# Splitting q in compact form and placing it by DMA: a fused attention and two-MLP kernel on one core

## The chip, the core and the metric

The kernel runs on one NeuronCore of a Trainium2 chip. The core has a matrix engine (TensorE, PE in the profile; its weight loads are PEld), VectorE (DVE), ScalarE (ACT), GpSimd (POOL) and SyncE (SP), which here only issues DMAs, and 16 DMA engines. SBUF is the working memory of 128 partitions, PSUM holds what PE writes. Each engine takes its own instructions in order and meets the others at semaphores. The metric is the time of one execution on the device in microseconds; lower is better.

## What is computed

A linear attention with decay per head, then two MLP layers on its output:

```python
# q, k, v: (4, 8, 768, 64) float32
gamma = 1.0 - 2.0 ** (-5.0 - np.arange(H))
for t in range(S):
    state = gamma * state + outer(k[:, :, t], v[:, :, t])
    y[:, :, t] = scale * (q[:, :, t] @ state)
x = y as (3072 tokens, 512)
h = x @ w_in                       # 512 -> 1024
solu = h * softmax(h)
x = layer_norm(solu) * g_ln @ w_out
h = x @ w2_in                      # 512 -> 2048
out = (h * cos(h)) @ w2_out
```

## The kernel before

Every product is made to near float32 precision out of three matmuls in a shorter format (F32R): a matrix a is split into a high part, a_h, which is a copy of a in F32R, and a low part, a_l = a - a_h. Then a b is taken as a_h b_h + a_l b_h + a_h b_l (`products`, L304 to L313; the matmuls show as L308, L310, L311). Each split costs a copy, mostly on ACT, and a subtraction, on DVE or POOL.

The first half, to about 460 us, holds the attention and the first MLP layer. It runs over 24 tiles of 128 tokens: 4 batches (b) of 6 tiles. Batch 0 stands unrolled (`head`), batches 1 to 3 are a loop (`body`), and a `tail` finishes. The second half, `superblock`, is the second MLP layer, over blocks of 768 tokens.

The order of the work on every engine is written out by hand in STEP (L85): a list of step names, each with how many tiles it lies behind. In iteration n the step ("SC", 1) works on tile n - 1, and so on; every engine walks the same list and does its share of each step. The steps that matter here, in their order within an iteration:

- PK, PV (tile n): ACT copies k_h and v_h; POOL multiplies q by its decay (L934) and k by its own (L943) in place in `raw`, and subtracts k_l and v_l (L927).
- SC (n - 1): PE makes the scores of q and k (from q_h, q_l, k_h, k_l); DVE masks them into p_m (L1056), ACT copies p_h (L738). PL: DVE subtracts p_l (L1063).
- T0, T1 (n - 3): PE transposes, ACT copies z_h (L771), DVE subtracts z_l (L1140). L1a, L1b (n - 2): PE multiplies x by w1_in; DVE takes the maximum nmax (L1107), ACT the exponential (L765).
- WS, WH, WD, WE: the weights of the second MLP layer are prepared in 20 units: POOL makes four sums (L987), ACT and DVE split them (w_out, L786 and L1151; wo_out, L789 and L1156), SP loads and stores them. 16 units lie beside the tiles.
- O0, O1 (n - 1): PE makes the attention's output in two halves out of p, v, the state and q; ACT copies x_h (L747), DVE subtracts x_l (L1087).
- PQ, PN (n): the splits of q and of the decayed k (n_h, n_l).
- L2a, L2b (n - 3): PE multiplies z by w1_out. SQ (n - 2): ACT squares for the variance (L780). CEN: DVE centres (L1127) and works out the scale (L1131, L1135), POOL raises it to the power -1/2 (L963). POOL's next instructions are those of PK of the next iteration.

q has a block form. Two heads share the 128 partitions: head 2p in partitions 0 to 63, head 2p + 1 in 64 to 127. For the scores of both heads in one matmul the kernel wants them side by side with zeros in the other half: q_h and q_l are [128, 2, 4, 2, 128] (parity of the tile, pair of heads, half a, token), of which partitions 64 a to 64 a + 63 are filled in half a, and the rest is zero from a memset at the start (L1018). Before the change step PQ fills these places directly: ACT with two copies of 64 partitions (L729), and for the low part POOL subtracts in partitions 0 to 63 (L953, shown as L927) and DVE in 64 to 127 (L1047). In the first two tiles of all (`by_dve`, FIRST = 2) DVE makes both. PE's step SC waits for both low parts (semaphores q_lo). SP's `load_next` (L381) waits for n_lo and for DVE's q_lo before it loads tile t + 2 over the same `raw`; behind it in SP's queue follow `store_yt` and, in the next iteration, `swap_unit` with the stores and loads of the weight units (L423).

Of the kernel before, what the change touches and what calls it, by code (L numbers as in the profile page):

```python
# [23 lines left out]
ALU = mybir.AluOpType  # L24
# [62 lines left out]
        ("L2a", 3), ("O1", 1), ("YT", 4), ("SL", 1), ("SQ", 2), ("L2b", 3), ("CEN", 2), ("WH", 0),  # L87
# [4 lines left out]
def build(nc, qT, kT, kn, vn, consts, w1_in, w1_out, g_ln, w2_in, w2_out, y_scratch, w2_split,  # L92
          w2o_split, out):
    ctx = ExitStack()
    with ctx:
# [15 lines left out]
        with ExitStack() as one:  # L111
# [31 lines left out]
            mhalf = sb1("mhalf", [128, 1])  # L143
        with ExitStack() as two:
            def sb2(name, shape, dt=F32):
                return two.enter_context(nc.sbuf_tensor(name, shape, dt))


            w_raw = sb2("w_raw", [128, 8, 128])
            w_out = sb2("w_out", [128, 7, 2, 128], F32R)  # L150
            wo_raw = sb2("wo_raw", [128, DM])
            wo_out = sb2("wo_out", [128, 2, DM], F32R)
# [43 lines left out]
        q_lo = [sem("q_lo_a"), sem("q_lo_b")]  # L196
        qk_done = sem("qk_done")
# [132 lines left out]

        def unit_wait(eng, s, b, u, per=1):

            wait(eng, s, b, u, per_batch=PER_BATCH, per=per, i=per - 1)
# [28 lines left out]
        def _(sp):  # L362
# [18 lines left out]
            def load_next(t, par):  # L381

                sp.wait_ge(n_lo, t + 1)
                sp.wait_ge(q_lo[1], t + 1)
                load_tile(t + 2, par)
# [29 lines left out]
            load_next(1, 1)  # L415
            load_next(2, 0)
            load_next(3, 1)
# [25 lines left out]
            def tile(b, n):  # L443
                swap_unit(b, n)
                t = b * TILES + n
                if not isinstance(t, int) or t + 2 < NT:
                    load_next(t, n % 2)
                store_yt(t - LAG)
# [74 lines left out]
        def _(pe):  # L523
            def step(name, t, b):
                par = t % 2
                if name == "SC":

                    wait(pe, k_lo, b, t)
                    for s in q_lo:
                        wait(pe, s, b, t)  # L530
# [181 lines left out]
        def _(act):  # L712

            act.sem_inc(o_stored, 16)

            def step(name, t, b):
# [8 lines left out]
                elif name == "PQ":  # L725
                    wait(act, q_sc, b, t)
                    for a in range(2):
                        r = slice(64 * a, 64 * a + 64)
                        m = act.copy(q_h[r, par, :, a, :], raw[r, par, 0, :].rearrange(  # L729
                            "p (c t) -> p c t", c=PAIRS))  # L730
                    m.then_inc(q_hi, 1)
# [58 lines left out]
                elif name == "YC":  # L790
                    y_hi(0, t)
                elif name == "P":
                    slot(0, 0, t, True)

# [128 lines left out]
        def _(pool):  # L923
# [5 lines left out]
            def step(name, t, b):  # L929
# [20 lines left out]
                elif name == "PQ" and not by_dve(t, b):  # L950
                    wait(pool, q_hi, b, t)
                    wait(pool, q_lo[0], b, t - 1)
                    subtract(q_l[0:64, par, :, 0, :], raw[0:64, par, 0, :].rearrange(  # L953
                        "p (c t) -> p c t", c=PAIRS), q_h[0:64, par, :, 0, :])\
                        .then_inc(q_lo[0], 1)
# [33 lines left out]
            def y_sums(i):  # L989

                pool.wait_ge(ld_y, i * 16 + 16)
                pool.wait_ge(q_lo[1], NT)
# [20 lines left out]
        def _(dve):  # L1013
# [9 lines left out]
            def step(name, t, b):  # L1023
# [17 lines left out]
                elif name == "PQ":  # L1041
                    wait(dve, q_hi, b, t)
                    if by_dve(t, b):
                        dve.tensor_tensor(q_l[0:64, par, :, 0, :], raw[0:64, par, 0, :].rearrange(
                            "p (c t) -> p c t", c=PAIRS), q_h[0:64, par, :, 0, :].bitcast(F32),
                            ALU.subtract).then_inc(q_lo[0], 1)
# [298 lines left out]
```

## Time and profile before

| | |
|---|---|
| median of 3 runs | 975.4 us (975.04 to 975.67) |
| the profiled execution | 976.69 us |
| its span, first to last instruction | 974.9 us |
| PE clock granted, mean share of full speed | 0.988 |
| DVE, ACT and POOL busy, whole span | 733.6, 560.3, 265.6 us |

The profile is of one execution. A busy time is the time in which an engine ran instructions of its own; waiting at semaphores and issuing DMAs don't count. The busy shares differ between the halves: DVE shows eight or nine tenths in nearly all slices of the first half and five to seven in the second, and POOL, busy for some 12 us in each tile of the first half, does little in the second. So what bounds a tile has to be read from the first half alone: from the windows, the waits and the timeline of single tiles there.

### The profile page before, as it was taken

Reading aid. Unit: us, or ns where it says so; the run is one execution under the profiler, and the core shown is the slowest. Engines: PE = TensorE matmul, PEld = TensorE weight load, DVE = VectorE, ACT = ScalarE, POOL = GpSimd, SP = SyncE. Lnnn points to the kernel's source line nnn. Section 1 sums busy time; section 2 is a strip of 40 time slices with the busy share of each in tenths; the row PEclk is TensorE's granted clock in tenths of the full one; section 3 lists DMA queues with packets and bytes.
Section 4 is the critical chain, followed back from the end, with each engine's and each line's share of the span. In section 5 each row is a group of like instructions: output and inputs, shape, how many; then the busy total and the mean of one; then the engine's idle time right before and its main releaser. Section 6 shows DMA issues by size and latency. Waiting matters only on the chain.

```text
span 974.9 us, 14709 instructions
## 1 busy us (share of the span) xinstructions
PE 937.3 (96%) x4992; PEld 829.7 (85%) x4992; DVE 733.6 (75%) x1054; ACT 560.3 (57%) x922; POOL 265.6 (27%) x260
## 2 busy tenths in 40 slices
PE   3899999999999999999799999999999999999998
PEld 3688888888888888887699999999999999999997
DVE  7989899988999899987455677556676656766564
ACT  5656556647656656645454666455665546655463
POOL 2455576566575675642000000000000000000000
PEclk8799999999999999999999999999999999999999
DMA  7413464534563454435596534554445634364401
GB/s 272 152 65 114 141 206 135 186 137 134 190 213 114 151 194 134 164 117 173 194 333 228 161 111 129 184 174 117 124 116 181 188 113 118 112 190 118 119 11 65
DMA packets 106520, 148.18 MB, mean 152 GB/s; under 512 B 7408, under 2 KB 77040, under 8 KB 106480
## 3 DMA queue, kind: packets, MB, share of 16 engines
q1 hardware_dynamic: 106480, 147.69, 47.0%
q8 instruction: 20, 0.33, 0.1%
q14 instruction: 20, 0.16, 0.0%
HBM read 112.01 MB, written 35.65 MB: 151 GB/s over the span
## 4 chain that ended last, share of the span: by engine, by line
PE 67%; DVE 20%; issue 7%; ACT 4%; DMA 1%; DVEq 0%; POOL 0%; SPq 0%; ACTq 0%; POOLq 0%
PE bank L308 22%; PE bank L310 22%; PE bank L311 22%; DVE p_l L1063 3%; DVE z_l L1140 3%; DVE nmax L1107 3%; DVE p_m L1056 2%; DVE wo_out L1156 2%; ACT z_h L771 1%; DVE q_l L1047 1%; DVE work L1113 1%; DVE x_l L1087 1%; DVE s_l L1080 1%; PE bank L617 1%; DVE work L1148 1%
## 5 line engine op out<-in xcount | busy, mean ns | idle before, releaser
L308 PE MATMUL bank<-yc_h,ring 128*128 128x384 f32 x448 | 151.7, 339 | 5.9 <-ACT e L870 2.5
L310 PE MATMUL bank<-yc_l,ring 128*128 128x384 f32 x448 | 151.7, 339 | 0.0
L311 PE MATMUL bank<-yc_h,ring 128*128 128x384 f32 x448 | 151.3, 338 | 0.0
L1183 DVE SCALAR_TENSOR_TENSOR gg<-turns,c 128x768 f32<-128x768 int32 x64 | 61.0, 953 | 65.3 <-ACT turns L814 65.3
L987 POOL TENSOR_TENSOR y_raw<-y_raw,t 128x768 f32<-128x768 f32 x4 | 7.4, 1855 | 366.5 <-DVE yc_l L1165 366.5
L814 ACT ACTIVATE turns<-c 128x768 int32<-128x768 f32 x64 | 54.1, 846 | 80.0 <-DVE c L1253 77.2
L820 ACT ACTIVATE gg<-gg 128x768 f32<-128x768 f32 x64 | 54.1, 846 | 79.9 <-DVE gg L1190 79.8
L308 PEld LDWEIGHTS bank<-yc_h,ring 128*128 128x128 f32 x448 | 84.3, 188 | 14.8 <-issue 7.5
L310 PEld LDWEIGHTS bank<-yc_l,ring 128*128 128x128 f32 x448 | 84.4, 188 | 7.1
L308 PE MATMUL bank<-w1o_h,z_h 128*128 128x512 f32 x192 | 79.3, 413 | 6.9 <-DVE z_l L1140 6.9
L311 PEld LDWEIGHTS bank<-yc_h,ring 128*128 128x128 f32 x448 | 84.4, 188 | 0.0
L765 ACT ACTIVATE work<-bank,nmax 128x1024 f32<-128x1024 f32 x24 | 26.8, 1117 | 100.1 <-DVE nmax L1107 100.1
L308 PE MATMUL bank<-w1i_h,x_h 128*128 128x512 f32 x192 | 79.2, 413 | 3.0 <-DVE x_l L1087 2.0
L311 PE MATMUL bank<-w1i_h,x_l 128*128 128x512 f32 x192 | 76.2, 397 | 0.0
L310 PE MATMUL bank<-w1i_l,x_h 128*128 128x512 f32 x192 | 76.1, 396 | 0.0
L311 PE MATMUL bank<-w1o_h,z_l 128*128 128x512 f32 x192 | 75.6, 394 | 0.0
L310 PE MATMUL bank<-w2o,glo_h 128*128 128x512 f32 x192 | 75.3, 392 | 0.0
L310 PE MATMUL bank<-w1o_l,z_h 128*128 128x512 f32 x192 | 75.3, 392 | 0.0
L311 PE MATMUL bank<-w2o,glo_l 128*128 128x512 f32 x192 | 75.2, 392 | 0.0
L308 PE MATMUL bank<-w2o,glo_h 128*128 128x512 f32 x192 | 75.1, 391 | 0.0
L310 PE MATMUL bank<-w2o,ghi_h 128*128 128x512 f32 x192 | 74.9, 390 | 0.0
L311 PE MATMUL bank<-w2o,ghi_l 128*128 128x512 f32 x192 | 74.8, 390 | 0.0
(129 smaller groups left out, 2537.4 us busy)
## 6 DMA issues: line engine op xcount, KB each, us to landing
ring<-w_split SPq DMA_DIRECT2D x224, 256.0 KB, 2.8
w_split<-w_out SPq DMA_DIRECT2D x16, 896.0 KB, 4.8
w2o_split<-wo_out SPq DMA_DIRECT2D x16, 512.0 KB, 4.3
w2o<-w2o_split SPq DMA_DIRECT2D x8, 1024.0 KB, 7.8
raw<-kT SPq DMA_DIRECT2D x24, 256.0 KB, 2.6
raw<-qT SPq DMA_DIRECT2D x24, 256.0 KB, 3.0
raw<-kn SPq DMA_DIRECT2D x24, 256.0 KB, 3.7
raw<-vn SPq DMA_DIRECT2D x24, 256.0 KB, 4.7
```

The source lines that it names most:

```text
L308: eng.matmul(dst, ah, bh, start=first and i == 0, stop=False, skip_group_check=read_between)
L310: eng.matmul(dst, ah, bl, start=False, stop=False, skip_group_check=read_between)
L311: m = eng.matmul(dst, al, bh, start=False, stop=last_one and i == n - 1, skip_group_check=read_between)
L765: act.activation(e_b, ps_h[:, :, :].rearrange("p a n -> p (a n)"), ACT.Exp, bias=nmax[:, par:par + 1], accum_out=esum[:, par:par + 1]).the ...
L814: act.activation(turns[:, r, :], flat(c_32[:, r, :, :]), ACT.Copy, scale=INV_2PI)\
L820: act.activation(gg[:, r, :], gg[:, r, :], ACT.Sin, scale=0.5)\
L1056: dve.tensor_tensor(two_pairs(p_m[:, g, :]), two_pairs(ps_p[:, g, :]), mask[:, 4 * g:4 * g + 4, :].rearrange("p (j a) t -> p j a t", j=2), ...
L1063: dve.tensor_tensor(p_l[:, g, :], p_m[:, g, :], p_h[:, g, :].bitcast(F32), ALU.subtract).then_inc(pl_done, 1)
L1107: dve.tensor_reduce(nmax[:, par:par + 1], ps_h[:, :, :], AX.XY, ALU.max, negate=True).then_inc(nm_done, 1)
L1140: dve.tensor_tensor(z_l[:, 4 * g:4 * g + 4, :].rearrange("p k t -> p (k t)"), ps_t[:, :], z_h[:, 4 * g:4 * g + 4, :].rearrange("p k t -> p ...
L1156: dve.tensor_tensor(wo_out[:, 1, :], wo_raw[:, :], wo_out[:, 0, :].bitcast(F32), ALU.subtract).then_inc(wo_lo, 1)
L1183: dve.scalar_tensor_tensor(gg[:, r, :], turns[:, r, :], -TWO_PI_HI, flat(c_32[:, r, :, :]), ALU.mult, ALU.add)\
```

## The change

From tile 2 on, q is split in compact form. ACT copies all 128 partitions of q at once into a new tensor q_c; POOL subtracts all 128 at once, in place in `raw`. A new step QD, behind O1 in STEP, then has ACT issue four DMAs within SBUF: two put the high part from q_c into the two halves of q_h, and, after POOL's subtraction, two put the low part from `raw` into q_l. Each moves 64 partitions by 4 runs of 128 floats. DVE has no part in q any more but in tiles 0 and 1. PE's scores wait for the four DMAs (`q_placed`, semaphores q_put), and so do SP's load of tile t + 2, ACT's next copy into q_c (for the tile before) and POOL's use of the memory in the second half.

```diff
-        ("L2a", 3), ("O1", 1), ("YT", 4), ("SL", 1), ...
+        ("L2a", 3), ("O1", 1), ("QD", 0), ("YT", 4), ("SL", 1), ...
...
+            q_c = sb1("q_c", [128, 512], F32R)
...
+        def q_placed(eng, t, b):
+            if isinstance(b, int) and b == 0 and t < FIRST:
+                if t >= 0:
+                    eng.wait_ge(q_lo[0], t + 1)
+                    eng.wait_ge(q_lo[1], t + 1)
+            else:
+                eng.wait_ge(q_put[t % 2], b * (64 * TILES // 2) + 64 * (t // 2 + 1))
...
-            def load_next(t, par):
+            def load_next(b, n):
+                t = b * TILES + n
+                q_placed(sp, n, b)
                 sp.wait_ge(n_lo, t + 1)
-                sp.wait_ge(q_lo[1], t + 1)
-                load_tile(t + 2, par)
+                load_tile(t + 2, n % 2)
...
                 if name == "SC":
                     wait(pe, k_lo, b, t)
-                    for s in q_lo:
-                        wait(pe, s, b, t)
+                    q_placed(pe, t, b)
...
                 elif name == "PQ":
                     wait(act, q_sc, b, t)
-                    for a in range(2):
-                        r = slice(64 * a, 64 * a + 64)
-                        m = act.copy(q_h[r, par, :, a, :], raw[r, par, 0, :].rearrange(
-                            "p (c t) -> p c t", c=PAIRS))
-                    m.then_inc(q_hi, 1)
+                    if by_dve(t, b):
...
+                        return
+                    q_placed(act, t - 1, b)
+                    act.copy(q_c[:, :], raw[:, par, 0, :]).then_inc(q_hi, 1)
+                elif name == "QD" and not by_dve(t, b):
+                    wait(act, q_hi, b, t)
+                    place(q_h, par, q_c[:, :])
+                    wait(act, q_cl, b, t - FIRST)
+                    place(q_l, par, raw[:, par, 0, :])
...
+            def place(dst, par, src):
+                for a in range(2):
+                    r = slice(64 * a, 64 * a + 64)
+                    act.dma_start(dst[r, par, :, a, :].bitcast(F32),
+                                  src[r, :].bitcast(F32).rearrange("p (c t) -> p c t", c=PAIRS))\
+                        .then_inc(q_put[par], 16)
...
                 elif name == "PQ" and not by_dve(t, b):
                     wait(pool, q_hi, b, t)
-                    wait(pool, q_lo[0], b, t - 1)
-                    subtract(q_l[0:64, par, :, 0, :], raw[0:64, par, 0, :].rearrange(
-                        "p (c t) -> p c t", c=PAIRS), q_h[0:64, par, :, 0, :])\
-                        .then_inc(q_lo[0], 1)
+                    wait(pool, q_cl, b, t - FIRST - 1)
+                    subtract(raw[:, par, 0, :].bitcast(F32R), raw[:, par, 0, :], q_c[:, :])\
+                        .then_inc(q_cl, 1)
...
-                elif name == "PQ":
+                elif name == "PQ" and by_dve(t, b):
                     wait(dve, q_hi, b, t)
...
```

## Rows read from the trace of the kernel before

**Rows 1.** The page, part 1: busy time, share of the span, instructions.

```profile
PE 937.3 (96%) x4992; PEld 829.7 (85%) x4992; DVE 733.6 (75%) x1054; ACT 560.3 (57%) x922; POOL 265.6 (27%) x260
```

**Rows 2.** Windows: stretch, length, PE PEld DVE ACT POOL busy, clock, DMA share, GB/s.

```profile
46.40:429.10 382.70, 374.56 (x2193) 324.44 (x2192) 348.76 (x554) 231.08 (x426) 234.82 (x232) 1.00 0.44 148
```

**Rows 3.** Waits from 46.4 to 429.1: waiter <- releaser: us, times, longest.

```profile
PEld bank L308 <- DVE z_l L1140: 14.0, 20, 1.2
...
PEld bank L308 <- DVE x_l L1087: 2.1, 4, 0.6
...
PE bank L308 <- DVE p_l L1063: 1.4, 2, 0.8
```

**Rows 4.** Timeline of PE: start, us, line, operation, [idle before <- releaser].

```profile
312.37 0.39 PE L311 MATMUL bank<-w1o_h,z_l 128*128 128x512 f32 x1
313.00 0.50 PE L308 MATMUL bank<-w1o_h,z_h 128*128 128x512 f32 x1 [0.24 <-DVE z_l L1140]
313.34 0.40 PE L310 MATMUL bank<-w1o_l,z_h 128*128 128x512 f32 x1
313.57 0.40 PE L311 MATMUL bank<-w1o_h,z_l 128*128 128x512 f32 x1
```

**Rows 5.** Timeline of DVE, 302 to 319 us.

```profile
302.67 1.08 DVE L1151 TENSOR_TENSOR w_out<-w_raw,w_out 128x896 fp32r<-128x896 f32 x1
...
306.75 2.62 DVE L1063 TENSOR_TENSOR p_l<-p_m,p_h 128x512 fp32r<-128x512 f32 x2
...
312.26 0.69 DVE L1140 TENSOR_TENSOR z_l<-bank,z_h 128x512 fp32r<-128x512 f32 x1 [0.72 <-ACT z_h L771]
...
315.30 2.52 DVE L1047 TENSOR_TENSOR q_l<-raw,q_h 64x512 fp32r<-64x512 f32 x1
317.85 0.86 DVE L1087 TENSOR_TENSOR x_l<-bank,x_h 64x256 fp32r<-64x256 f32 x2
```

**Rows 6.** DVE's q_l, all: ns min/median/max, first and last start.

```profile
L1047 DVE TENSOR_TENSOR q_l<-raw,q_h x24: 690/2516/2522, 9.4 to 424.0; 64x512 fp32r<-64x512 f32 x24
```

**Rows 7.** Timeline of POOL, 302 to 318 us.

```profile
302.83 1.33 POOL L963 TENSOR_TENSOR scl<-scl,mhalf 128x1 f32<-128x1 f32 x1 [4.00 <-DVE scl L1135]
...
308.79 1.74 POOL L927 TENSOR_TENSOR v_l<-raw,v_h 128x512 fp32r<-128x512 f32 x1
...
315.99 1.28 POOL L927 TENSOR_TENSOR n_l<-raw,n_h 128x512 fp32r<-128x512 f32 x1
```

**Rows 8.** Timeline of ACT, 300 to 317 us.

```profile
300.32 0.94 ACT L786 CAST w_out<-w_raw 128x896 fp32r<-128x896 f32 x1
...
304.38 1.22 ACT L738 CAST p_h<-p_m 128x512 fp32r<-128x512 f32 x2 [1.57 <-DVE p_m L1056]
...
316.13 0.75 ACT L747 CAST x_h<-bank 64x256 fp32r<-64x256 f32 x2 [0.84 <-PE bank L311]
```

**Rows 9.** Timeline of all engines in the start-up, 39.5 to 43.7 us.

```profile
39.59 1.78 DVE L1047 TENSOR_TENSOR q_l<-raw,q_h 64x512 fp32r<-64x512 f32 x1
...
43.64 0.80 PE L308 MATMUL bank<-w1i_h,x_h 128*128 128x512 f32 x1 [1.36 <-DVE x_l L1087]
```

**Rows 10.** Timeline of SP's queue: start and length of DMA issues.

```profile
300.05 0.38 SPq L365 DMA_DIRECT2D raw<-qT  x1
300.53 0.38 SPq L367 DMA_DIRECT2D raw<-kn  x1
```

**Rows 11.** Chain that ended last, 212 to 214.5 us; ACTq is ACT's sequencer, L281 a wait.

```profile
212.54 0.64 ACT p_h L738 x2
...
213.23 0.04 ACTq L281
```

**Rows 12.** Timeline of the weight loads: the first one of SC of a tile.

```profile
320.25 0.19 PEld L308 LDWEIGHTS bank<-q_h,k_h 128*128 128x128 f32 x1
```

**Rows 13.** The page, part 6: DMA issues, KB each, median us to landing.

```profile
raw<-kT SPq DMA_DIRECT2D x24, 256.0 KB, 2.6
```

**Rows 14.** SP's stores of y (L389), all 24: us from issue to landing.

```profile
DMA to landing us min/median/max: 2.3/4.8/8.0
```

More of the change, by code:

```diff
@@ L86 @@
         ("DL", 1), ("T1", 3), ("WS", 0), ("O0", 1), ("SH", 1), ("U", 2), ("PQ", 0), ("PN", 0),
-        ("L2a", 3), ("O1", 1), ("YT", 4), ("SL", 1), ("SQ", 2), ("L2b", 3), ("CEN", 2), ("WH", 0),
+        ("L2a", 3), ("O1", 1), ("QD", 0), ("YT", 4), ("SL", 1), ("SQ", 2), ("L2b", 3), ("CEN", 2), ("WH", 0),
         ("WD", 0)]
@@ L196, in build @@
         q_lo = [sem("q_lo_a"), sem("q_lo_b")]
+        q_cl = sem("q_cl")
+        q_put = [sem("q_put0"), sem("q_put1")]
         qk_done = sem("qk_done")
@@ L414, in _ @@
                 load_w1(u)
-            load_next(1, 1)
-            load_next(2, 0)
-            load_next(3, 1)
+            load_next(0, 1)
+            load_next(0, 2)
+            load_next(0, 3)
             def pick(x, b, u):
@@ L446, in tile @@
                 if not isinstance(t, int) or t + 2 < NT:
-                    load_next(t, n % 2)
+                    load_next(b, n)
                 store_yt(t - LAG)
@@ L714, in _ @@
             act.sem_inc(o_stored, 16)
+            for s in q_put:
+                act.sem_inc(s, 64 * FIRST // 2)
             def step(name, t, b):
@@ L726, in step @@
                     wait(act, q_sc, b, t)
-                    for a in range(2):
-                        r = slice(64 * a, 64 * a + 64)
-                        m = act.copy(q_h[r, par, :, a, :], raw[r, par, 0, :].rearrange(
-                            "p (c t) -> p c t", c=PAIRS))
-                    m.then_inc(q_hi, 1)
+                    if by_dve(t, b):
+                        for a in range(2):
+                            r = slice(64 * a, 64 * a + 64)
+                            m = act.copy(q_h[r, par, :, a, :], raw[r, par, 0, :].rearrange(
+                                "p (c t) -> p c t", c=PAIRS))
+                        m.then_inc(q_hi, 1)
+                        return
[6 more added lines that the diff above has]
+                    place(q_l, par, raw[:, par, 0, :])
                 elif name == "PN":
@@ L793, in step @@
                     slot(0, 0, t, True)
+            def place(dst, par, src):
+                for a in range(2):
+                    r = slice(64 * a, 64 * a + 64)
+                    act.dma_start(dst[r, par, :, a, :].bitcast(F32),
+                                  src[r, :].bitcast(F32).rearrange("p (c t) -> p c t", c=PAIRS))\
+                        .then_inc(q_put[par], 16)
             def y_hi(i, p):
@@ L991, in y_sums @@
                 pool.wait_ge(ld_y, i * 16 + 16)
-                pool.wait_ge(q_lo[1], NT)
+                for s in q_put:
+                    pool.wait_ge(s, 64 * NT // 2)
                 pool.wait_ge(n_lo, NT)
@@ L1040, in step @@
                         .then_inc(n_lo, 1)
-                elif name == "PQ":
+                elif name == "PQ" and by_dve(t, b):
                     wait(dve, q_hi, b, t)
[L1043 to L1046, printed above, removed]
+                    dve.tensor_tensor(q_l[0:64, par, :, 0, :], raw[0:64, par, 0, :].rearrange(
+                        "p (c t) -> p c t", c=PAIRS), q_h[0:64, par, :, 0, :].bitcast(F32),
+                        ALU.subtract).then_inc(q_lo[0], 1)
                     dve.tensor_tensor(q_l[64:128, par, :, 1, :], raw[64:128, par, 0, :].rearrange(
```

## The prediction, made before the changed kernel was run

> **What bounds the kernel now.** I read the page first: matmuls cover 96% of the span [rows 1]. The change touches only the first half, 24 tiles of 128 tokens. For it I took the windows view: in the 382.70 us from 46.40 to 429.10, which hold 21 tiles (18.2 us each), PE is busy 374.56 us, DVE 348.76, ACT 231.08 and POOL 234.82 [rows 2]. So PE sets the pace and DVE stands right behind it, at 91%. What a relief of DVE can give is only what PE still waits for, and the waits view lists that for the same stretch: the weight loads wait 14.0 us in 20 places for z_l and 2.1 us in 4 for x_l, and PE 1.4 us in 2 for p_l [rows 3]. A weight load runs ahead of its matmul, so its wait is not all lost. The timeline of one such place tells the loss: matmuls that start 0.23 apart elsewhere (313.34 and 313.57) start at 312.37, 313.00 and 313.34 [rows 4], so 0.63 + 0.34 - 2 x 0.23 = 0.51 us are lost there. The wait there is of the mean length (14.0 / 20 = 0.70), so twenty are about 10.2 us; x_l at the same ratio is 1.5, and with p_l's 1.4 some 13 us is all that the loop can return.
>
> Why is z_l late? The second z_l, at 312.26, waits for ACT's z_h, which stands behind the softmax exponential on ACT; that waits for nmax on DVE, and nmax follows p_l, whose two subtractions take 2.62 us [rows 5]. Alone two of 128x512 would take about 1.4 (a q_l subtraction took 0.69 at its shortest, [rows 6]). The excess is POOL: its v_l runs from 308.79 to 310.53 [rows 7] behind other work of its own, and DVE, with both inputs in SBUF, gets in only between POOL's instructions. The same is plain for q_l itself: DVE starts it at 315.30, POOL's n_l ends at 317.27, DVE ends at 317.82 [rows 5, 7].
>
> **What the change removes.** Per tile from tile 2 on: DVE's q_l subtraction (median 2.52 us, [rows 6]; 22 of the 24) and one of ACT's two copies of q. POOL's subtraction grows from 64 to 128 partitions; n_l has that shape and takes 1.28 [rows 7], so this costs nothing. The ACT copy saves its time before a wait: ACT is idle 0.84 us for PE before x_h [rows 8], so on ACT it is worth nothing.
>
> On DVE the next instruction after q_l is x_l at 317.85 [rows 5]. Its input x_h runs from 316.13 to 316.88 [rows 8], so x_l can start at 316.9, 0.95 us earlier; not 2.5, because PE's O1 is late next. Behind x_l stand the copy of y, s_l, the centring and two scl instructions, the last of which releases POOL (302.83 for the tile before, where POOL's first instruction then took 1.33 beside DVE's w_out, [rows 7]). POOL's row of q, k, n and v work begins some 0.8 to 1.0 us earlier, so v_l, p_l and nmax end earlier, and z_l comes some 0.6 us earlier. PE loses 0.51, so the wait just goes. With 0.1 to spare it won't go everywhere: I take three quarters of 10.2, 7.7 us. With x_l 1.5 and half of p_l, 0.7, that is 9.9.
>
> The start-up has one place more. There PE idles 1.36 us for x_l, which stands on DVE behind q_l (1.78 us from 39.59) and the split of a weight [rows 9]: 1.4.
>
> **What the change adds.** (a) Four DMAs issued by ACT behind x_h of O1. This trace has no ACT issue; SP's are the nearest, 0.48 apart [rows 10]. From below nearly nothing bounds it (0.05), from above I put 0.6; I take 0.45, near SP's, 1.8 us for four. (b) Where they start. ACT's sequencer runs ahead of its arithmetic: a later wait of it was over at 213.27, when the two p_h copies that began at 212.54 (1.22 for two, [rows 8]) ran until 213.76 [rows 11]. So the first issue comes about 0.1 us after x_h starts, the issues lie beside x_h for 0.65, and the square behind them is about 1.1 us late, not 1.8. Behind the square on ACT stand the y scaling, the w_out cast at 300.32, k_h, v_h, and p_h at 304.38 with 1.57 idle before it [rows 8]. So p_h has cover for 1.1 and not for 1.8 (then it is 0.2 late). The cast would end at 301.25 + 1.1 = 302.35, and DVE's w_out starts at 302.67 [rows 5], in time too.
>
> (c) The landing, on which it turns. PE's scores (SC) now wait for all four DMAs. Their first weight load is at 320.25 [rows 12], x_h of the same tile at 316.13 [rows 8]; between them lies PE work alone, so these 4.12 us are fixed. The last issue starts at 0.1 + 3 x 0.45 = 1.45. A load of 256 KB lands in 2.6 us in the median [rows 13], a store of 256 KB, in the same runs of 512 bytes, in 2.3 at its shortest and 4.8 in the median, behind the loads [rows 14]. The DMA engines move 148 / 0.44 = 336 GB/s at full share [rows 2], so 128 KB are 0.39 us and 256 KB 0.78: 2.3 - 0.4 = 1.9 is the lower bound, 4.8 the upper. I take 2.3, near the undisturbed rows, as little else is in the queues then: the loads that stood there now wait for these very DMAs. Sum 3.75, in time by 0.4; for tiles where it isn't I put 1.0 us in all.
>
> (d) SP's load of raw for tile t+2 now waits for that landing instead of for q_l: some 2 us later than now (q at 300.05, [rows 10]). It is needed a whole tile later, 18 us off. Behind it on SP stand the y store, then the w_out store and the next weight load. These waited for DVE's w_out (over at 303.75, [rows 5]) anyway, so the weight load slips by about 0.5 us, and POOL's four small sums that need it lie about 2 us ahead of POOL's next q: nothing. (e) ACT waits for POOL's compact q_l, which POOL starts as soon as q is copied and which takes 1.3 us: over before x_h starts, nothing. The waits for the tile before (q_c free, POOL's tail) are long met.
>
> The profiled execution took 976.69 us, 1.8 around a span of 974.9, and is 1.3 above the median. Sum: -9.9 - 1.4 + 1.0 = -10.3; the extra waits with their register work on ACT and POOL, some 0.02 to 0.04 us each, I put at 0.4: -9.9. On the median of 975.4 that is 965.5.
>
> **The rivals.** 1. Slower: the placed q lands too late. PE then waits at SC in all 22 tiles. It decides where the last landing is later than 4.12 us after x_h starts, and the gain is gone where it is 0.5 us later than that. If the issues wait for x_h to end (0.75), come 0.48 apart and land in 2.6, it is 4.8, 0.67 late: 15 us lost against 11 gained, 979. If transfers between 64 partitions run at half the rate, the last one takes 0.39 longer itself and each of the three before it holds it up by 0.78 - 0.45 = 0.33: 3.75 + 1.4 = 5.15, 1.0 late, 22 us against 11, 986. For it: the margin is 0.4 us, and no row here has a DMA within SBUF or of 64 partitions. Against: the nearest rows give 3.75. Chance 0.27, likeliest 984. The Trainium skill (SBUF — State Buffer, "Door 1: The DMA port swizzle") says that 64 partitions reach 8 of the 16 ports, 196 GB/s at 1 MiB, and (same page, "Can I just issue two DMAs to hit both halves?") that a second DMA for the other half hardly helps. By it the four would move their 512 KB in some 2.7 us, an estimate, and this rival would hold; no row of this trace shows it either way.
>
> 2. Slower: ACT is late. If an issue costs 0.6 and none lies beside x_h, the w_out cast is 2.4 us late, DVE's w_out meets POOL's next instruction, and p_m, p_h and z_l come 0.5 to 1 us late: 16 tiles with a weight unit x 0.6 = 9.6, less the 3 us of start-up and x_l: 982. Against it are [rows 11]. Chance 0.08.
>
> 3. The relief doesn't reach PE. POOL starts earlier, but p_l meets another of its instructions and z_l stays where it is. Left are start-up and x_l, 1.4 + 1.5, less 1.0 for waits: 973.5. For it: p_m, at the head of the chain to z_l, follows PE's scores, which do not move. Chance 0.15.
>
> **How the numbers follow.** The forecast has 0.50, its own range 960 (all 13 and 1.4 returned, and rounding) to 971. The rivals have 0.27, 0.08 and 0.15. About 2 us (0.2%) is what a measurement of this kernel can tell from no change: half of rival 3 lies within, and the near misses of rival 1. Faster 0.58, same 0.13, slower 0.29. For eight in ten the range is 959 to 984: it leaves out the worse half of rival 1 and little else.
>
> **What would show it.** In the changed kernel: no q_l on DVE after tile 1; ACT issues 0.45 apart, the first within 0.2 us of x_h; landings near 2.3; no idle time of the weight load before SC (if it waits for a DMA, rival 1); the weight loads' wait for z_l down from 14.0 to under 5 us (unchanged, rival 3); p_h no later behind p_m (else rival 2); the p_l pair down from 2.62 toward 2. I am wrong first of all if the landing takes 2.8 us or more.

## The result and the profile after

The changed kernel took 1000.4 us in the median of four runs (994.8 to 1002.95), the kernel before on the same chip 975.5: a ratio of 1.024 with a 95% interval from 1.0191 to 1.0288. It is slower by 24.9 us, well outside the forecast range of 959 to 984. The profiled execution took 1000.49 us around a span of 998.7; before it was 976.69 around 974.9, so 23.8 us are to be found in the two traces.

Part 1 of the page of the changed kernel (answers to [rows 1]):

```profile
PE 946.3 (95%) x4992; PEld 831.2 (83%) x4992; DVE 687.4 (69%) x1032; ACT 544.1 (54%) x900; POOL 253.2 (25%) x260
```

The columns are busy time, share of the span and instructions. DVE lost 46.2 us of work (733.6 before) and ACT 16.2 (560.3), as intended. The work is gone and the time is longer, so only waits can tell more. The waits view of the changed kernel from 46.4 to 445 us (waiter <- releaser: us, times, longest; it answers to [rows 3], which listed z_l 14.0 in 20 and p_l 1.4 in 2):

```profile
ACT work L803 <- issue: 39.0, 20, 2.1
...
DVE w_out L1181 <- ACT w_out L809: 16.1, 16, 1.0
PEld bank L311 <- DVE p_l L1093: 15.8, 16, 1.0
PE bank L311 <- DVE p_l L1093: 12.2, 17, 0.8
...
PEld bank L311 <- DVE z_l L1170: 6.2, 7, 1.2
PEld bank L606 <- DVE z_l L1170: 5.9, 16, 2.8
PEld bank L311 <- DMA q_l<-raw: 5.1, 12, 0.8
PEld bank L311 <- issue: 4.3, 11, 0.8
```

Three things stand here. The wait that the change was to remove has gone from 14.0 in 20 places to 6.2 in 7, at the matmuls that [rows 3] showed. The wait that I feared most, for the landing, is there and is small: 5.1 in 12, with 4.3 in 11 more put down to "issue" at the same place. And there is a new family of waits that come 16 times, once for each tile with a unit of weights: DVE for ACT's w_out, PE for DVE's p_l, PE's transposes (L606) for z_l.

How the time is spread. The first matmul of SC marks a tile; I cut both traces there, at tiles 3 and 22 (windows view; the columns are those of [rows 2]). The first row is the changed kernel, the second the kernel before:

```profile
66.38:428.72 362.34, 345.68 (x1980) 292.81 (x1981) 271.69 (x481) 197.21 (x371) 203.84 (x217) 1.00 0.55 179
```

```profile
64.47:410.68 346.21, 338.33 (x1982) 292.66 (x1980) 315.40 (x500) 211.08 (x389) 216.16 (x216) 1.00 0.47 157
```

Nineteen tiles cost 362.34 instead of 346.21 us: 16.1, or 0.85 each in the mean. They don't lose alike. The four tiles without a weight unit change by -0.6 to +0.7. Of those with one most lose 0.9 to 1.1 and one 1.4; the first tile of batches 1 to 3 loses 1.6 (18.7 instead of 17.1) and the second 0.7 (19.4 instead of 18.7). The rest of the 23.8: up to SC of tile 2 the changed kernel is 2.45 ahead (43.92 against 46.37); tile 2 takes 22.46 instead of 18.09, 4.4 lost; the last tile 2.9 more, and the way from there to the end another 2.9. -2.45 + 4.4 + 16.1 + 2.9 + 2.9 = 23.8.

**One tile of the changed kernel.** Timeline of ACT, and of its sequencer (ACTq), from 309 to 319 us:

```profile
309.37 0.36 ACT L770 CAST x_h<-bank 64x256 fp32r<-64x256 f32 x1 [1.59 <-PE bank L314]
309.38 0.60 ACTq L822 DMA_DIRECT2D q_h<-q_c  x1
...
310.01 0.64 ACTq L822 DMA_DIRECT2D q_h<-q_c  x1
310.69 1.32 ACTq L822 DMA_DIRECT2D q_l<-raw  x2
312.05 1.15 ACT L803 ACTIVATE work<-work,nmu 128x1024 f32<-128x1024 f32 x1 [1.94 <-issue]
...
313.91 0.93 ACT L809 CAST w_out<-w_raw 128x896 fp32r<-128x896 f32 x1
...
317.58 1.22 ACT L761 CAST p_h<-p_m 128x512 fp32r<-128x512 f32 x2 [1.18 <-DVE p_m L1086]
```

The four issues fill 309.38 to 312.01 almost without a gap, 0.60 to 0.66 each. ACT's arithmetic is done with x_h at 310.12 and stands still for 1.94 us, until the square begins at 312.05. Before it began 0.02 after x_h.

DVE from 314.8 on, and PE's first matmul of O0:

```profile
314.87 2.08 DVE L1181 TENSOR_TENSOR w_out<-w_raw,w_out 128x896 fp32r<-128x896 f32 x1 [1.01 <-ACT w_out L809]
316.87 1.28 DVE L1086 TENSOR_TENSOR p_m<-bank,cst 128x512 f32<-128x512 f32 x2
...
319.32 0.69 DVE L1170 TENSOR_TENSOR z_l<-bank,z_h 128x512 fp32r<-128x512 f32 x1 [0.57 <-ACT z_h L794]
319.92 2.10 DVE L1093 TENSOR_TENSOR p_l<-p_m,p_h 128x512 fp32r<-128x512 f32 x2
```

```profile
321.48 0.39 PE L311 MATMUL bank<-p_h,v_h 128*128 128x256 f32 x1 [0.76 <-DVE p_l L1093]
```

And POOL:

```profile
314.71 1.29 POOL L965 TENSOR_TENSOR raw<-raw,cst 128x512 f32<-128x512 f32 x1
```

DVE has nothing to do from 313.86 to 314.87: w_out is next in its order, and its input comes from ACT's late cast. When it arrives, POOL has begun its multiplication of q (314.71), and DVE's w_out takes 2.08 instead of the 1.08 of [rows 5]. w_out ends 0.95 behind the end of POOL's multiplication (316.95 and 316.00), nearly its own length alone. So p_m begins at 316.87, 3.05 after the first weight load of SC at 313.82; before it began 1.63 after it (303.67 and 302.04). Of the 1.42 between these, w_out's later start is 0.42 (1.05 behind SC's first weight load and not 0.63) and its longer run 1.0: the meeting costs more than the lateness that brings it about. ACT's p_h, z_h, DVE's z_l and p_l follow it one behind the other, and PE stands at the end of the row: its weight load waits 0.21 us at the transposes, and PE 0.76 at O0. A full tile with a weight unit, one that isn't near the start of a batch, takes 19.4 instead of 18.45 us.

### The profile page after: what moved, and what is told of

Same layout as the page of the kernel before. It is cut to its first block, busy times and chain, and to the rows that moved or that the text cites. A ratio compares the mean times of both kernels' runs of the same rounds, so it can differ in the third digit from the quotient of the medians.

```text
span 998.7 us, 14765 instructions
## 1 busy us (share of the span) xinstructions
PE 946.3 (95%) x4992; PEld 831.2 (83%) x4992; DVE 687.4 (69%) x1032; ACT 544.1 (54%) x900; POOL 253.2 (25%) x260
## 4 chain that ended last, share of the span: by engine, by line
PE 67%; DVE 11%; issue 9%; ACT 8%; ACTq 4%; DMA 1%; DVEq 0%; POOL 0%; SPq 0%; POOLq 0%
PE bank L311 23%; PE bank L314 22%; PE bank L313 22%; DVE p_l L1093 4%; ACTq L822 4%; DVE p_m L1086 3%; ACT z_h L794 1%; ACT w_out L809 1%; ACT p_h L761 1%; DVE nmax L1137 1%; DVE z_l L1170 1%; ACT x_h L770 1%; ACT work L803 0%; DMA raw<-qT 0%; ACT work L788 0%
```

## The experiments

The theory I took to the chip (**the cover**): the issues hold up ACT's arithmetic by 2 us, longer than the work behind it can bear; the lateness reaches PE by way of w_out and p_m. Its rivals: **the landing** (PE waits for the placed q), and **no relief** (taking q_l from DVE is worth nothing, so that any cost shows in full). Where a kernel leaves something out, its expectation says so.

**1. Relief alone.** The kernel before without DVE's half of the subtraction after tile 1.

```diff
-                elif name == "PQ":
+                elif name == "PQ" and by_dve(t, b):
...
-                    for s in q_lo:
-                        wait(pe, s, b, t)
+                    wait(pe, q_lo[0], b, t)
...
```

In tiles 0 and 1, where DVE makes both halves, this kernel also makes them in the other order. From tile 2 on it leaves half of the low part with old values.

> The kernel before, without DVE's q_l subtraction after tile 1 (partitions 64 to 127 of the low part keep old values), no DMAs added: what the relief alone is worth. Theory A (the relief reaches PE through an earlier POOL row, as the prediction had it; the loss of the changed kernel comes from ACT's issues): 963 to 967 us, the weight loads' wait for z_l down from 14.0 us to under 5. Rival R (the relief does not reach PE): 971 to 975, that wait unchanged.

Measured: 969.25 us, ratio 0.9925 (0.9907 to 0.9944). There is relief, 6.3 us of it, but the time lies 2 us above the range of theory A, and the weight loads' wait for z_l is 6.3 us in 6 places and not under 5. In this trace a full tile takes 17.89 us against 18.45, and PE has no wait for z_l in it any more; the nineteen tiles from 3 on gain 7.6 us. What the forecast counted and didn't come is elsewhere. In the first two rounds of STEP in a batch a weight load still waits 1.16 to 1.23 for z_l (0.33 in one of the six). And tile 2, in the start-up, takes 20.6 instead of 18.1: PE stands 1.20 for z_l at its transposes, and from 54 to 56 us the granted clock is 0.50.

**2. Issues alone.** The kernel before with four DMAs of the same shape, issued by ACT at the same place, that move the mask into a spare tensor and that nobody waits for.

```diff
+                elif name == "QD" and not by_dve(t, b):
...
+                    for half in range(2):
+                        for a in range(2):
+                            r = slice(64 * a, 64 * a + 64)
+                            act.dma_start(dump[r, :, (a + half) % 2, :],
+                                          cst[r, MASK0:MASK0 + 512].rearrange(
+                                              "p (c t) -> p c t", c=PAIRS)).then_inc(dumped, 16)
```

> The kernel before, with four DMAs of 64 partitions by 4 runs of 128 floats added on ACT behind O1, from the constants into a tensor that nobody reads; only ACT's next four wait for them. The cost of issuing alone, with no landing that anyone waits for and no relief. Theory A (four issues of 0.65 us hold up ACT's square and the w_out cast, DVE's w_out meets POOL, p_m is late): 990 to 1000 us. Theory B (PE's wait at SC for the landing is the loss): 975 to 978. Theory C (DMA traffic delays the weight units): 978 to 985.

Measured: 995.75 us, ratio 1.0208 (1.0186 to 1.0231): 20.2 us slower. No data of this kernel depends on these DMAs, so there is no landing that PE waits for. What is left is the issuing and the traffic (theory C); experiment 3 moves as many bytes without the loss, so the loss is that of issuing. The waits view (46.4 to 429 us) shows the same family as the changed kernel:

```profile
ACT work L792 <- issue: 40.4, 20, 2.4
PEld bank L310 <- DVE z_l L1152: 18.8, 18, 1.2
...
PEld bank L310 <- DVE p_l L1075: 9.0, 12, 1.0
DVE w_out L1163 <- ACT w_out L798: 7.8, 12, 1.0
```

The path is the same and the meeting another: here DVE stands 0.49 us for w_out, w_out takes 1.09, and it is p_l, beside POOL's v_l, that is long, 3.27 instead of 2.62.

**3. Another issuer.** The changed kernel, with the four DMAs issued by SP ahead of its load of tile t + 2.

```diff
-                elif name == "QD" and not by_dve(t, b):
-                    wait(act, q_hi, b, t)
-                    place(q_h, par, q_c[:, :])
...
+            def place_q(b, n):
+                if not by_dve(n, b):
+                    wait(sp, q_hi, b, n)
+                    place(q_h, n % 2, q_c[:, :])
+                    wait(sp, q_cl, b, n - FIRST)
+                    place(q_l, n % 2, raw[:, n % 2, 0, :])
```

> The changed kernel with the same four DMAs per tile issued by SP ahead of its load of tile t+2, none by ACT. Theory A: as the relief alone, 963 to 970 us; ACT's square starts right behind x_h, the last placed part lands over 1 us ahead of SC. Theory B: PE still waits at SC, 995 or more. Theory C (more traffic and SP's loads, which still come behind the landing): 985 to 1000.

Measured: 967.1 us, ratio 0.9910 (0.9892 to 0.9928). That is within theory A's range. 33 us lie between this kernel and the changed one, and they differ in who issues, and thereby when. SP's queue, and ACT beside it:

```profile
305.30 1.27 SPq L397 DMA_DIRECT2D q_h<-q_c  x2
306.68 1.26 SPq L397 DMA_DIRECT2D q_l<-raw  x2
```

```profile
307.78 0.74 ACT L784 CAST x_h<-bank 64x256 fp32r<-64x256 f32 x2 [1.98 <-PE bank L314]
308.55 1.15 ACT L817 ACTIVATE work<-work,nmu 128x1024 f32<-128x1024 f32 x1
```

An issue takes SP as long as it took ACT, 1.27 for two. But nothing of SP's is due, the square follows x_h at once, and the first issue starts when q_c is there, 2.5 us ahead of x_h, so that the landing is out of question too. A full tile takes 17.89 us, as in experiment 1, and tile 2 takes 19.1: there PE stands 1.19 at the same transposes, and the granted clock stays at 1.00.

**4. w_out behind p_m.** The changed kernel, with DVE's w_out moved in STEP from the end of an iteration to behind SC of the next.

```diff
-STEP = [..., ("SC", 1), ("WE", 1), ..., ("CEN", 2), ("WH", 0), ("WD", 0)]
+STEP = [..., ("SC", 1), ("WD", 1), ("WE", 1), ..., ("CEN", 2), ("WH", 0)]
```

> The changed kernel with DVE's subtraction of w_out moved behind p_m (step WD of tile n - 1 right after SC). Theory A: its meeting with POOL's multiplication no longer delays p_m, so 16 tiles get some 0.9 us back: 983 to 988 us. Theory B or C: p_m is not what is late for PE, 998 to 1002.

Measured: 996.97 us, ratio 1.0219 (1.0188 to 1.025). That is 3.4 us less than the changed kernel, which lies within the spread of the two (994.8 to 1002.95 and 995.75 to 1000.65), so a gain isn't shown. It is in any case not the bulk of the loss: a miss for theory A, and by its time nearer to theories B and C. DVE's timeline tells why:

```profile
311.51 1.41 DVE L1085 TENSOR_TENSOR p_m<-bank,cst 128x512 f32<-128x512 f32 x2 [0.97 <-PE bank L313]
312.83 2.08 DVE L1180 TENSOR_TENSOR w_out<-w_raw,w_out 128x896 fp32r<-128x896 f32 x1
314.83 1.53 DVE L1185 TENSOR_TENSOR wo_out<-wo_raw,wo_out 128x512 fp32r<-128x512 f32 x1
```

p_m is on time now. But w_out still lies beside POOL's row of instructions, takes 2.08, and wo_out 1.53; both now stand between p_m and z_l, so z_l (316.28) and p_l (316.88) are late instead of p_m. The long w_out was moved and not avoided. So this run doesn't speak against the cover, and it doesn't show it either; whether it matters when w_out's input comes, experiment 6 has to tell.

**5. SP issues, and ACT issues idle ones as well.** The kernel of experiment 3 with the four idle DMAs of experiment 2.

```diff
+                elif name == "QD" and not by_dve(t, b):
+                    for half in range(2):
+                        for a in range(2):
+                            act.dma_start(dump[r, :, (a + half) % 2, :], cst[r, MASK0:MASK0 + 512]...)
```

> q placed by DMAs from SP as in e_sp, and four idle DMAs of the same shape issued by ACT where the changed kernel issues its own; only ACT's next four wait for them. It has the changed kernel's issues on ACT without its late landing. Theory A alone (issues on ACT carry the whole loss): 996 to 1002 us. Theory A with B (the issues carry most, PE's wait at SC for the landing some 0.2 to 0.35 us a tile): 989 to 995.

Measured: 1010.84 us, ratio 1.0348 (1.0331 to 1.0366), against 967.1 without the idle ones. That ACT's issues are enough to undo the gain is plain; that it is 43.7 us, twice what they cost in experiment 2, was not expected. A part of it is TensorE's clock. Windows view, 2 us each (clock in the third column from the end):

```profile
312.00:314.00 2.00, 1.83 (x9) 1.83 (x10) 2.00 (x4) 0.11 (x1) 1.29 (x3) 0.61 1.03 413
314.00:316.00 2.00, 2.00 (x9) 1.75 (x8) 1.28 (x5) 1.99 (x5) 0.46 (x1) 0.54 0.02 6
```

PE waits 0.52 us for z_l and 0.75 for p_l around 311, and then the granted clock stands near 0.5, the lower of its two levels, until about 316. Six of its tiles with a unit last 21.1 to 21.8 us; those without a fall last 19.5. The time of this run therefore doesn't tell the landing from the issues, and I draw no size from it. Single tiles do tell something: full tiles with a unit and without a fall last 19.45 to 19.64 us, as in the changed kernel (19.35 to 19.56), though no q lands late here.

**6. ACT's casts ahead of O1.** The changed kernel with WH, ACT's casts of w_out and wo_out, moved in STEP from the end to behind PN, so that they are done before the issues.

```diff
-... ("PQ", 0), ("PN", 0), ("L2a", 3), ("O1", 1), ("QD", 0), ..., ("CEN", 2), ("WH", 0),
+... ("PQ", 0), ("PN", 0), ("WH", 0), ("L2a", 3), ("O1", 1), ("QD", 0), ..., ("CEN", 2),
```

> The changed kernel with ACT's casts of w_out and wo_out (step WH) moved ahead of O1, into the 1.6 us in which ACT waits for PE. The four issues still hold up ACT's square by 2 us. Theory A1 (within A, the late w_out cast is what delays p_m, through DVE's w_out and its meeting with POOL): DVE's w_out has no idle time before it, p_m follows SC at once, 978 to 986 us. Theory A2 (the late square and what follows it, scl and POOL's row, delay PE): 993 to 1002.

Measured: 975.8 us, ratio 1.000 (0.998 to 1.0021): 24.6 us less than the changed kernel, by a move of two casts, and 2 us better than theory A1 had it. Its waits (46.4 to 429 us):

```profile
ACT work L803 <- issue: 38.2, 21, 1.9
...
PEld bank L311 <- issue: 5.2, 12, 1.0
PEld bank L311 <- DMA q_l<-raw: 4.9, 12, 0.8
```

ACT still stands for 38.2 us behind its issues, and it matters little. DVE's wait for w_out is gone and that for p_l is down to 0.2 in one place. DVE's w_out:

```profile
299.79 1.08 DVE L1181 TENSOR_TENSOR w_out<-w_raw,w_out 128x896 fp32r<-128x896 f32 x1
300.88 1.41 DVE L1086 TENSOR_TENSOR p_m<-bank,cst 128x512 f32<-128x512 f32 x2
```

Undisturbed, 1.08 long, and p_m begins 1.02 after SC's first weight load at 299.86. What is left is the wait at SC, for the landing: a full tile takes 18.04 to 18.17 us here and 17.89 in experiment 3, 0.2 us more, and the nineteen tiles 4.2 us more. The other 4.4 us between the two traces (spans 973.3 and 964.7) lie in tile 2 (2.1), the last tile (1.4) and the start. In tile 2 PE stands 1.19 at its transposes as in experiment 3, but here the granted clock falls to 0.51.

**7. The same casts moved in the kernel before.** The control for experiment 6: the same edit, without compact q and without DMAs.

```diff
-... ("PN", 0), ("L2a", 3), ("O1", 1), ..., ("CEN", 2), ("WH", 0),
+... ("PN", 0), ("WH", 0), ("L2a", 3), ("O1", 1), ..., ("CEN", 2),
```

> The kernel before with nothing changed but the casts WH of ACT (w_out, wo_out) ahead of O1. It tells whether the 24.6 us that this move gave the changed kernel answer to the issues or would be had without them. Theory A (they answer to the issues; the cast of w_out ends at 301.25 here, 1.4 ahead of DVE's w_out): 974 to 977, no change. Rival B (an earlier w_out of DVE is worth something by itself): 967 to 972.

Measured: 976.8 us, ratio 1.0008 (0.9999 to 1.0016). Without issues the place of the casts is worth nothing in the kernel before, and experiment 11 says the same of the kernel with compact q; the 24.6 us answer to the issues.

**8. The high part's DMAs ahead of O1.** The changed kernel, with the two DMAs of q_h in a step QH ahead of O1 and only those of q_l behind it.

```diff
-... ("L2a", 3), ("O1", 1), ("QD", 0), ...
+... ("L2a", 3), ("QH", 0), ("O1", 1), ("QD", 0), ...
```

> The changed kernel with the two DMAs of the high part issued ahead of O1, where ACT waits 1.6 us for PE, and the two of the low part behind it as before. Two issues of 0.65 us are then in idle time, the last landing comes 0.65 + 2.4 us after x_h begins, 1 us ahead of SC, and the square is late by 0.6 us instead of 2. Theory A: 967 to 974 us, no wait at SC. If two issues cost what four do: over 985.

Measured: 968.9 us, ratio 0.992 (0.9903 to 0.9937). ACT and its sequencer:

```profile
290.90 1.27 ACTq L823 DMA_DIRECT2D q_h<-q_c  x2
293.24 0.37 ACT L771 CAST x_h<-bank 64x256 fp32r<-64x256 f32 x1 [1.85 <-PE bank L314]
293.25 0.60 ACTq L823 DMA_DIRECT2D q_l<-raw  x1
...
294.56 1.16 ACT L804 ACTIVATE work<-work,nmu 128x1024 f32<-128x1024 f32 x1 [0.58 <-issue]
```

The same engine, the same four issues, 31.5 us less. Two of them lie where ACT waits for PE anyway, the square is 0.58 late and not 1.94, and PE's waits for a landing are gone. So 31.5 us are not the price of the issues alone; experiment 6, which keeps the late landing, tells how much of them goes with it.

**9. Two idle issues.** Experiment 2 with two DMAs for four: in proportion, or with a threshold?

```diff
-                    for half in range(2):
+                    for half in range(1):
```

> The kernel before with two idle DMAs of 64 partitions by 4 x 512 bytes issued by ACT behind O1, where four gave 995.75. Two issues of 0.63 hold ACT up by 1.3, less the 0.6 that lie beside x_h: the w_out cast ends 0.7 later, at 302.0, still ahead of DVE's w_out at 302.67. Theory A (a threshold: the issues cost nothing until the cast is behind DVE's turn): 974.5 to 979. Rival B (the cost is in proportion to the issues): half of 20.3, 985.5, 983 to 988.

Measured: 979.6 us, ratio 1.0035 (1.0024 to 1.0046): 3.9 us slower, where four cost 20.2. It is 0.6 above the range that I had given the threshold, and far from half of 20.2. The square is 0.65 late here; full tiles keep their 18.45 us, and 2.8 us come from three tiles, one in each of batches 1 to 3, that last 18.06 instead of 17.14 and have a wait for z_l that wasn't there. So the cost of an issue isn't a price by the piece: two lie mostly under cover, the next two cost 16 us. The threshold isn't quite free, though: 3.9 us are clear of the noise.

**10. GpSimd makes both halves, without DMAs.** The kernel before, in which POOL subtracts both halves of q_l.

```diff
-                    subtract(q_l[0:64, par, :, 0, :], raw[0:64, par, 0, :].rearrange(
-                        "p (c t) -> p c t", c=PAIRS), q_h[0:64, par, :, 0, :])\
-                        .then_inc(q_lo[0], 1)
+                    for a in range(2):
+                        r = slice(64 * a, 64 * a + 64)
+                        subtract(q_l[r, par, :, a, :], raw[r, par, 0, :].rearrange(
+                            "p (c t) -> p c t", c=PAIRS), q_h[r, par, :, a, :])\
+                            .then_inc(q_lo[a], 1)
...
```

> The kernel before, in which GpSimd subtracts both halves of q_l itself from tile 2 on (two subtractions of 64 partitions in place, 1.29 each) and no DMA is issued. DVE is relieved as in the changed kernel, ACT keeps its two copies of q. Theory A (the gain is DVE's relief and nothing needs the compact form): POOL's n_l ends at 318.5 instead of 317.3 and POOL's next instruction comes at 321, so POOL has cover: 968 to 971, the time of the kernel with half of the low part left out. Rival B (x_l of DVE, which could start at 316.9, meets the second subtraction and n_l of POOL and is no earlier than before, so that z_l stays late): 974 to 978, with z_l waits near 14 us in 20 places.

Measured: 970.9 us, ratio 0.9951 (0.9939 to 0.9964). POOL:

```profile
328.13 2.65 POOL L927 TENSOR_TENSOR q_l<-raw,q_h 64x512 fp32r<-64x512 f32 x2 [3.13 <-ACT q_h L729]
```

Two subtractions take 2.65 us, 1.35 more than one, and POOL is still idle 3.13 before them and 1.4 behind n_l. More than half of the best kernel's gain is to be had with no DMA at all; compact form and DMAs add 3.8 us to it (967.1).

**11. Both remedies.** Experiment 3 with the casts ahead of O1.

```diff
-... ("PN", 0), ("L2a", 3), ("O1", 1), ..., ("CEN", 2), ("WH", 0),
+... ("PN", 0), ("WH", 0), ("L2a", 3), ("O1", 1), ..., ("CEN", 2),
```

> The changed kernel with SP issuing the four DMAs and with the casts WH of ACT (w_out, wo_out) ahead of O1. Theory A (with ACT's stream free of issues w_out of DVE is met by nothing any more, so the casts' place is worth nothing): 965.5 to 968.5, as with SP alone. Rival B (the meeting of w_out of DVE with GpSimd's scl still holds up p_m in part; an earlier cast takes it away, as it took away more than the loss when ACT issued): 960 to 965.

Measured: 967.0 us, ratio 0.9907 (0.9893 to 0.9921), the same as experiment 3 to 0.2 us. Once ACT issues nothing, there is nothing for the move to mend. The two remedies work on one cause.

**12. What makes an issue long.** A single profiled run: the kernel before with four idle DMAs of four shapes behind O1: all 128 partitions by one run of 2 KB, 64 by 2 KB, 128 by 4 x 512 bytes, 64 by 4 x 512 bytes.

```diff
+                    act.dma_start(dump[:, 0, :], cst[:, m0:m0 + 512])
+                    act.dma_start(dump[r, 1, :], cst[r, m0:m0 + 512])
+                    act.dma_start(dump[:, 2:4, :]..., runs)
+                    act.dma_start(dump[r, 2:4, :]..., runs[r, :, :])
```

> The kernel before with four idle DMAs of different shapes on ACT per tile, from constants to a tensor that nobody reads: 128 partitions x 1 run of 2 KB; 64 x 1 run of 2 KB; 128 x 4 runs of 512 bytes; 64 x 4 runs of 512 bytes. What makes an issue take 0.65 us instead of SP's 0.38? If ACT's sequencer is slower: all four 0.6. If the runs count: the first two 0.38, the others 0.6 or more. If 64 partitions count: the second and fourth 0.6. If SBUF at both ends counts: all four 0.6, which one more shape has to tell from the first case. No time is expected to matter.

Measured: 996.35 us, near experiment 2. The lines of the four issues (ns, min/median/max):

```profile
L741 ACTq DMA_DIRECT2D dump<-cst x22: 508/509/553, 38.7 to 444.6; - x22
L742 ACTq DMA_DIRECT2D dump<-cst x22: 613/624/1117, 39.3 to 445.1; - x22
L743 ACTq DMA_DIRECT2D dump<-cst x22: 640/642/674, 39.9 to 445.9; - x22
L745 ACTq DMA_DIRECT2D dump<-cst x22: 674/688/699, 40.6 to 446.6; - x22
```

The plainest shape takes 0.51, where SP's loads of `raw` took 0.38 [rows 10] and its y store, in runs of 512 bytes over 128 partitions, 0.41. Neither the runs nor the 64 partitions double anything. All four have SBUF at both ends, and SP's loads and stores don't. The issuer alone doesn't explain it: SP took 0.61 to 0.62 in the median for the DMAs of experiment 3, as long as ACT nearly. But the order of the four was never changed, and in the changed kernel, where the shapes are equal, the first took 0.60 and the fourth 0.65; so how much of the rise from 0.51 to 0.69 is the shape's and how much the place's in the row stays open, as does what in "SBUF at both ends" costs the time.

## Why the prediction was wrong

**The bound and the relief: right in kind, too large in size.** PE waited for z_l behind DVE, and in full tiles that wait went; in all it fell from 14.0 in 20 to 6.2 in 7, where I had said under 5. The p_l pair fell from 2.62 to 2.10. The sum of relief and start-up was 11.3 us (10.3 with 1.0 for the landing against it). Taken alone (experiment 1) it was 6.3, so that term was too large for that kernel: the tiles from 3 on gave 8.1 of the 9.9, the start-up 1.2 of its 1.4 at first, and then tile 2 took 2.5 us more, with the clock at 0.50, which no term had. With SP issuing, the span fell by 10.2 us (964.7 against 974.9) and the median by 8.5.

**(a) The issue: the step that failed.** I took 0.45 from SP's loads and gave 0.6 as the upper bound. Measured: a median of 0.628 and 0.643 for q_h and q_l, 0.65 apart, so four are 2.63 us and not 1.8; both medians exceed even my upper bound. Against 1.8 in the sum that is 0.83 us more a tile. The nearest rows were loads from another memory, and the bound above them was no bound: I had no row for it and set it close to the value that I liked. The lines of the two in the changed kernel:

```profile
L822 ACTq DMA_DIRECT2D q_h<-q_c x44: 597/628/1186, 39.2 to 443.9; - x44
L822 ACTq DMA_DIRECT2D q_l<-raw x44: 627/643/773, 40.6 to 445.8; - x44
```

**(b) Where they start: right**, 0.01 us after x_h; 0.7 of them lie beside it, as said. With 2.63 the square is 1.94 late instead of 1.1.

**(b) The cover behind the square: the step that turned a small error into the loss.** I had put the end of the w_out cast at 302.35 against DVE's start at 302.67, a margin of 0.32 for a lateness of 1.1, with an issue time that I knew to 0.15 at best, times four. With 1.94 the cast would be 0.5 late by that account. It ends 1.0 us after DVE is ready for it, because DVE, relieved of q_l, is there 0.6 earlier in the tile: 0.04 behind SC's first weight load (313.86 and 313.82), where it was 0.63 behind (302.67 and 302.04). The relief itself ate into the cover, and my sum had no such term. I compared only against p_h's idle time and wrote rival 2 off for [rows 11]; these told when the first issue starts, and nothing of how long four take. Rival 2 was the right mechanism in every link (cast late, DVE's w_out meets POOL, p_m, p_h and z_l late, 16 tiles), and I gave it 0.08. Its condition, that no issue lies beside x_h, did not even hold. Its size was 0.6 a tile and 982 us; a tile with a unit lost 0.7 to 1.6, most of them 0.9 to 1.1, and the relief isn't left whole, since PE now waits for p_l and its weight loads at the transposes. I had looked for the loss at the landing, and it came by the other way.

**(c) The landing: right in kind, 0.7 off in size.** The landing itself was forecast at 2.3 and took 2.4:

```profile
DMA to landing us min/median/max: 2.4/2.4/4.2
```

The fourth starts at 1.98 and not 1.45 behind x_h, and lands 4.41 behind it (313.78 and 309.37), where 4.12 was what PE leaves. In experiment 6, where little else holds PE up, that is 0.2 us a tile, 4.2 in nineteen, against 1.0 in my sum. It is the issue's length again. Rival 1, the likeliest of the rivals at 0.27, had the landing at 0.67 to 1.0 late and was not what happened.

One premise of rival 1 held, the half rate between 64 partitions. Windows in which nothing moves but these DMAs, two of the changed kernel and one of experiment 12 with its 256 KB over 128 partitions (last column: GB/s):

```profile
196.10:196.60 0.50, 0.50 (x3) 0.40 (x3) 0.47 (x2) 0.00 (x0) 0.00 (x0) 1.00 0.80 202
197.70:198.10 0.40, 0.40 (x3) 0.32 (x3) 0.40 (x2) 0.40 (x1) 0.00 (x0) 1.00 0.89 205
```

```profile
155.90:156.40 0.50, 0.50 (x4) 0.41 (x3) 0.47 (x2) 0.00 (x0) 0.00 (x0) 1.00 1.01 385
```

The Trainium skill (SBUF — State Buffer, "Door 1: The DMA port swizzle") gives 196 GB/s for 64 partitions at 1 MiB, and the trace agrees. It cost little all the same. At 205 GB/s 128 KB take 0.64 us, and the issues come 0.65 apart, so they hardly queue behind one another; rival 1 had them 0.45 apart. And the 2.3 us of my sum came from 256 KB over 128 partitions, which hold the DMA engines as long as 128 KB over 64: in experiment 12 the two landed in 2.3 and 2.4. The long issues that made the loss are also what kept this rival small.

**(d) SP's loads: nearly right.** They wait for the landing; POOL waits 34.2 us in 15 places for a weight load that it hardly waited for before (1.3 us of idle time in all), where I had put nothing. It cost PE little: experiment 8 keeps 20.3 us of it in 14 places, and its full tiles take 17.89 us.

**What was in no term.** Tile 2 loses 4.4 us: PE idles 2.65 at its transposes for z_l, and then the clock falls. The windows of 2 us in the changed kernel (from 50 to 52 PE did nothing):

```profile
52.00:54.00 2.00, 1.35 (x7) 1.36 (x8) 2.00 (x4) 0.00 (x0) 0.00 (x0) 0.70 0.00 0
54.00:56.00 2.00, 2.00 (x11) 2.00 (x11) 1.96 (x5) 1.04 (x2) 0.00 (x0) 0.50 0.00 0
56.00:58.00 2.00, 2.00 (x11) 1.65 (x10) 1.32 (x3) 1.97 (x7) 0.00 (x0) 0.95 0.00 0
```

In the last tile PE waits 2.30 at SC, where the second issue takes 1.19 us and a placement up to 4.2 to land, beside the 1.5 MB load of y that SP issues at 446.13. And 2.9 us are lost behind the last tile; there the p_l pair takes 4.36 beside POOL's sums of y. I tried neither of the two by itself.

**How the parts add up.** By the traces, relief alone is -6.8 us and issues alone +19.0, together 12.2; the changed kernel is at +23.8. The other 11.6 are 6.0 in the nineteen tiles, 2.8 behind the last tile, 2.2 in the last tile, and 0.5 up to the end of tile 2. The 6.0 look like the 4.2 of the landing in experiment 6 and something more, but that isn't shown: in experiment 5, with relief and issues and no late landing, full tiles without a fall of the clock are as long as in the changed kernel. It may as well be that relief and issues don't add, as w_out's cover shrank with the relief. That the last tile and the end belong to the placing by ACT is argued from where they stand in the trace, and only partly shown: with SP issuing, the last tile takes 17.9 us, the end is as before (545.8 us from there on) and tile 2 takes 19.1.

## What to carry to other kernels

Here the engine that issued DMAs paid for each with its own time, 39.0 us of ACT's time in 20 tiles. The price has to come from a row of the same kind of transfer; where there is none, multiply the doubt by the number of issues before comparing it with the margin. Then follow the whole queue behind the issues to the first instruction of another engine that needs it, and ask not only how late that one will be but what it will run beside. Issues belong on an engine with nothing due, or into an idle stretch: the same four DMAs were worth -8.5 us on SP, -7.4 in two pairs on ACT (968.9 beside 976.4), and +24.9 in one row on ACT. The place of the work that is held up counts as much: with two casts moved ahead, the one row on ACT cost nothing against the kernel before (975.8 and 976.4).

## What the runs showed of the hardware that I had not expected

- Issuing a DMA from SBUF to SBUF takes 0.51 (128 partitions by 2 KB) to 0.69 us (64 by 4 x 512 bytes) on ACT and 0.61 to 0.62 (64 by 4 x 512 bytes) on SP, in the median, against 0.38 for SP's loads of `raw`.
- The cost of issues is not linear: two cost 3.9 us and four 20.2, at the same place.
- A subtraction of DVE with both inputs in SBUF went from 1.08 to 2.08 us beside POOL's multiplication (DVE w_out, 314.87 to 316.95; POOL 314.71 to 316.00). The Trainium skill (GPSIMD Engine Reference, "1. Specifications") lists GpSimd's SBUF interfaces as shared with VectorE, with contention where a DVE instruction has two SBUF inputs, and the trace agrees.
- DMAs within SBUF moved 202 to 205 GB/s between 64 partitions and 385 between 128, so 128 KB and 256 KB landed in 2.4 and 2.3 us.
- The granted clock fell to 0.50, the lower of its two levels, and came back within 4 us after a stop of PE of 2.65 us, and to 0.54 after two stops of 0.52 and 0.75 close together. The length of a stop alone doesn't tell it: one of 2.30 (changed kernel, 450.06) left the clock at 1.00, and one of 1.19 to 1.20 at the same place in tile 2 was followed by 0.50 to 0.51 in experiments 1 and 6 and by 1.00 in experiments 3 and 8.
